# Attention on one core: the tensor engine's work regrouped from one step to two

### What is the reference?

```python
q_bits = (np.einsum('bhsd,dk->bhsk', q, proj) > 0)        # 6 bits, the same for k
mask = q_bucket[:, :, :, None] == k_bucket[:, :, None, :]
scores = np.where(mask, scale * np.matmul(q, k.transpose(0, 1, 3, 2)), -1e9)
attn = np.exp(scores - np.max(scores, axis=-1, keepdims=True))
attn = attn / (np.sum(attn, axis=-1, keepdims=True) + 1e-09)
return np.matmul(attn, v)
...
# then a layer with g = h * tanh(log1p(exp(h))), then 8 experts mixed by a normalised gate
```

### Which lines change?

Every engine's loop now goes over two steps at a time. TensorE takes the scores of both coming steps, the first step's transposes, a third of the values, and the second step's transposes. The values come once in each two steps, as before, but between the transposes. The queries' bits of the next pair come after step 5 of a pair instead of after step 6, and the keys' bits stay after step 7; their places in the item sequence follow. VectorE and ScalarE are ordered to match.

```diff
--- before.py
+++ after.py
@@ -145,10 +145,10 @@
         if n < 2:
             return 2 + n
         pair, s = divmod(n - 2, PS)
-        return 4 + 14 * pair + s + ((s > 6) + (s > 7) if pair + 1 < PAIRS else 0)
+        return 4 + 14 * pair + s + ((s > 5) + (s > 7) if pair + 1 < PAIRS else 0)
 
     def bits_item(pair, side):
-        return side if pair == 0 else 4 + 14 * (pair - 1) + (7, 9)[side]
+        return side if pair == 0 else 4 + 14 * (pair - 1) + (6, 9)[side]
 
     def pair_scored(pair):
 
@@ -332,19 +332,21 @@
                 last = pe.transpose(out_ps[(c + 1) % 2][:, t * P:(t + 1) * P], rows, ident[:, :])
             last.then_inc(recips_ready, 1)
 
-        def step(n):
+        def two_steps(n):
             pair, s = divmod(n, PS)
             w, i = divmod(n, CS)
             if n + 2 < STEPS:
                 scores(n + 2)
-            if w >= 1 and i in (1, 3, 5):
+                scores(n + 3)
+            turn(n)
+            if w >= 1:
                 values(w - 1, i // 2)
-            turn(n)
-            if w >= 1 and i == 3:
+            turn(n + 1)
+            if w >= 1 and i == 2:
                 reciprocals(w - 1)
+            if s == 4 and pair + 1 < PAIRS:
+                bits(pair + 1, 0)
             if s == 6 and pair + 1 < PAIRS:
-                bits(pair + 1, 0)
-            if s == 7 and pair + 1 < PAIRS:
                 bits(pair + 1, 1)
 
         pe.wait_ge(proj_ready, 3)
@@ -357,8 +359,8 @@
         bits(0, 1)
         scores(0)
         scores(1)
-        for n in range(STEPS):
-            step(n)
+        for n in range(0, STEPS, 2):
+            two_steps(n)
 
         pe.wait_ge(x_lo_ready, PAIRS // 2)
         pe.wait_ge(items_used, score_item(STEPS - 1) + 1)
@@ -431,19 +433,21 @@
             dve.tensor_tensor(o_norm[:, cols], out_ps[c % 2][:, 0:HS], inv_sb[:, :], ALU.mult)\
                .then_inc(normed, 1)
 
-        def step(n):
+        def two_steps(n):
             pair, s = divmod(n, PS)
             w, i = divmod(n, CS)
             if n + 2 < STEPS:
                 clamp(n + 2)
+                clamp(n + 3)
+            move_right(n)
             if w >= 2 and i == 0:
                 normalise(w - 2)
-            move_right(n)
             if w >= 1 and i == 0:
                 invert(w - 1)
+            move_right(n + 1)
+            if s == 4 and pair + 1 < PAIRS:
+                query_bits(pair + 1)
             if s == 6 and pair + 1 < PAIRS:
-                query_bits(pair + 1)
-            if s == 7 and pair + 1 < PAIRS:
                 key_bits(pair + 1)
 
         dve.memset(eps_col[:, :], EPS).then_inc(eps_set, 1)
@@ -527,23 +531,25 @@
             act.wait_ge(normed, 2 * pair + 2)
             act.activation(x_slice(x_hi, pair), o_norm[:, :], ACT.Copy).then_inc(x_hi_ready, 1)
 
-        def step(n):
+        def two_steps(n):
             pair, s = divmod(n, PS)
             w, i = divmod(n, CS)
             if w >= 1 and i == 0:
                 add_eps(w - 1)
             move_left(n)
-            if w >= 1 and i == 1:
-                spread(w - 1)
             if n + 2 < STEPS:
                 exponentials(n + 2)
-            if n + 3 == STEPS:
+                exponentials(n + 3)
+            move_left(n + 1)
+            if w >= 1 and i == 0:
+                spread(w - 1)
+            if n + 4 == STEPS:
                 act.preload_act_table_set("mish")
             if w >= 1 and i == 4:
                 move_recips(w - 1)
-            if w >= 3 and w % 2 == 1 and i == 1:
+            if w >= 3 and w % 2 == 1 and i == 2:
                 x_high((w - 3) // 2)
-            if s == 7 and pair + 1 < PAIRS:
+            if s == 6 and pair + 1 < PAIRS:
                 query_mask(pair + 1)
 
 
```

### Where does the old version spend its time?

How to read it: one execution, slowest core, us unless ns; L and a number is a source line. 1 busy time by engine, 2 the same in 40 slices (tenths; PEclk the granted TensorE clock), 3 DMA queues, 4 the chain that set the end, 5 groups by cost and what they waited for, 6 DMA issues and landing times.

```text
span 1526.4 us, 19789 instructions
## 1 busy us (share of the span) xinstructions
PE 1507.1 (99%) x7737; PEld 1301.5 (85%) x7737; DVE 711.9 (47%) x1255; ACT 557.0 (36%) x1031; POOL 560.8 (37%) x419
## 2 busy tenths in 40 slices
PE   8999999999999999999999999999999999999999
PEld 7777776888888888889988998899988998899888
DVE  7677765111122366644544444445444454444444
ACT  6777776444454432224222232222322322223221
POOL 4553463544444435233152241431513315224140
PEclk9999999999999999999999999999999999999999
DMA  4222121332221101010110110101101011011011
GB/s 159 68 89 94 63 77 70 124 97 97 97 97 55 58 14 56 0 56 17 40 56 1 55 44 13 56 1 56 56 1 55 16 40 56 1 56 43 14 35 63
DMA packets 35501, 81.83 MB, mean 54 GB/s; under 512 B 4176, under 2 KB 6352, under 8 KB 35408
## 3 DMA queue, kind: packets, MB, share of 16 engines
q1 hardware_dynamic: 35408, 80.56, 16.4%
HBM read 74.65 MB, written 3.15 MB: 51 GB/s over the span
## 4 chain that ended last, share of the span: by engine, by line
PE 97%; DVE 2%; issue 1%; ACT 0%; DMA 0%; SPq 0%
PE ps L1000 11%; PE ps L999 11%; PE ps L998 11%; PE wide_ps L930 10%; PE wide_ps L932 10%; PE wide_ps L931 10%; PE ps L319 4%; PE ps L304 4%; PE wide_ps L588 3%; PE ps L641 3%; PE wide_ps L587 3%; PE ps L640 3%; PE wide_ps L589 3%; PE ps L642 3%; PE wide_ps L271 2%; PE wide_ps L272 2%
## 5 line engine op out<-in xcount | busy, mean ns | idle before, releaser
L1000 PE MATMUL ps<-w_lo,ge_hi 128*128 128x512 f32 x768 | 300.2, 391 | 0.0
L999 PE MATMUL ps<-w_hi,ge_lo 128*128 128x512 f32 x768 | 299.9, 391 | 0.0
L998 PE MATMUL ps<-w_hi,ge_hi 128*128 128x512 f32 x768 | 299.6, 390 | 0.0
L877 POOL TENSOR_TENSOR w_lo<-stage_a,w_hi 128x512 fp32r<-128x512 f32 x64 | 63.8, 1017 | 513.9 <-ACT w_hi L1087 513.9
L1270 DVE SCALAR_TENSOR_TENSOR out_sb<-ps,route,out_sb 128x512 f32<-128x512 f32 x168 | 126.1, 751 | 228.4 <-PE ps L1000 228.4
L1127 ACT ACTIVATE ge_hi<-c 128x384 fp32r<-128x384 f32 x192 | 96.9, 526 | 295.7 <-DVE c L1232 166.2
L1000 PEld LDWEIGHTS ps<-w_lo,ge_hi 128*128 128x128 f32 x768 | 144.1, 188 | 30.3
L999 PEld LDWEIGHTS ps<-w_hi,ge_lo 128*128 128x128 f32 x768 | 144.2, 188 | 28.6
L998 PEld LDWEIGHTS ps<-w_hi,ge_hi 128*128 128x128 f32 x768 | 144.3, 188 | 28.2
L930 PE MATMUL wide_ps<-xa_hi,w_hi 128*128 128x384 f32 x448 | 150.4, 336 | 0.4 <-ACT t L1118 0.4
L932 PE MATMUL wide_ps<-xa_hi,w_lo 128*128 128x384 f32 x448 | 150.1, 335 | 0.0
(11 more groups left out here) (162 smaller groups left out, 2995.2 us busy)
## 6 DMA issues: line engine op xcount, KB each, us to landing
staged<-slices SPq DMA_DIRECT2D x44, 512.0 KB, 3.6
stage_a<-slices SPq DMA_DIRECT2D x32, 512.0 KB, 5.2
stage_b<-slices SPq DMA_DIRECT2D x64, 256.0 KB, 2.8
q_raw<-q_t SPq DMA_DIRECT2D x16, 384.0 KB, 3.1
k_raw<-k_t SPq DMA_DIRECT2D x16, 384.0 KB, 4.0
v_sb<-v_p SPq DMA_DIRECT2D x16, 192.0 KB, 2.5
out<-out_sb SPq DMA_DIRECT2D x12, 256.0 KB, 2.0
q_mask<-q_st SPq DMA_DIRECT2D x14, 192.0 KB, 3.0
```

The source lines that it names most:

```text
L998: pe.matmul(bank, ge_hi[:, f, rows], w2_hi[:, f, :], start=(f == 0), stop=False)
L999: pe.matmul(bank, ge_lo[:, f, rows], w2_hi[:, f, :], start=False, stop=False)
L1000: last = pe.matmul(bank, ge_hi[:, f, rows], w2_lo[:, f, :], start=False, stop=(f == 3))
```

### How fast was the old version?

| what | before |
|---|---|
| time, median of 3 | 1529.52 us |
| profiled execution: its own time | 1528.44 us |
| profiled execution: its span | 1526.4 us |
| TensorE matmuls busy | 1507.1 us (99%) |
| VectorE / ScalarE / GpSimd busy | 711.9 / 557.0 / 560.8 us |
| chain that ended last, by engine | PE 97%, DVE 2%, issue 1% |

### Did it help?

The edit cost 0.78% of the run time.

The changed kernel takes 1541.03 us (median of 6 runs, 1539.31 to 1542.36), the kernel before 1529.33 us in its 6 runs: a ratio of 1.0078, 95% interval 1.0068 to 1.0089. That is 11.7 us slower, twice what was predicted.

What follows compares the result with a forecast made beforehand. The prediction took TensorE's own order to bound the attention. From 1529.5 us it took off 4 for fewer changes of kind and added 8.6 for waits at the bits and 1 for the first chunk: about 1535 us, range 1529 to 1540.

Steps and rivals of the forecast that it cites:

- The waits behind the bits: TensorE's second scores directly behind the keys' and queries' bits wait for VectorE's comparisons: 1.2 us more in each of 7 pairs, 8.6 us.
- The gain of 4 us from fewer changes of kind: TensorE's attention loop: each two steps lose one change of matmul kind, 0.09 us in some 46 double steps, about 4 us.
- The first chunk: Start of the attention, with no values between its transposes: should lose another 1 us.
- The strongest way to the other side: Transposes-to-values on TensorE is free, doubling the gain to 8 us, and waits are half as long: about 1526.5 us; faster 0.13.

### Why was the prediction right in direction and half in size?

The prediction said 1535 us; 1541.03 us was measured against 1529.33 us before. The main cause of the loss is the one that it named: TensorE's two groups of scores now stand directly behind the hash bits, in a sequence of two PSUM buffers, and the second scores must wait until VectorE has read the bits. With the keys' bits alone moved ahead of a third of the values the changed kernel fell from 1541.03 to 1529.90 us. With the queries' bits moved up too, and GpSimd's splitting of the coming heads put early enough to serve them, it fell to 1524.38 us, and a pair of heads from 31.66 to 29.37 us.

- **The waits behind the bits, predicted at 8.6 us, measured at 9.7 us.** The step: an item of the sequence needs the one two before it to be read, so the second scores wait out VectorE's comparisons. It was sound. The keys' comparisons took 1.96 us and the queries' 1.02 us, and the second scores started 2.21 and 1.35 us after the first, against forecasts of 2.22 and 1.28. A pair grew by 1.41 us instead of the predicted 1.2: behind each wait the first score matmul needed 0.28 us to the next one (105.61 to 105.89) instead of 0.17, since no weights had been loaded ahead; twice 0.11 us is what the forecast lacked. Six pairs make 8.5 us; ahead of them lies one more queries' wait, 0.72 us, and behind them a longer keys' wait, 0.5 us.
- **The gain of 4 us from fewer changes of kind: it did not exist.** This is the step that failed. The prediction took the one change that no row priced, from transposes to values, for as dear as that from scores to values, 0.09 us, and put nothing in its sum for the case that it is dearer. The trace after has 0.75 us for six transposes ahead of values and 0.57 us for six ahead of scores, so it costs 0.18 us, just the two changes of 0.09 us that it replaced. A double step took 4.30 us before and 4.29 to 4.32 us after.
- **The first chunk, predicted at 1 us, measured at about 2.6 us.** This term had the right reason and too small a size, without a row behind it. The stretch from the first to the second comparison of keys, in which this chunk lies, grew by 3.3 us, of which 0.72 us is a queries' wait. With no values between them, the second transposes of a double step waited 0.34 us for ScalarE's move and 0.19 us for VectorE's, and each of the three double steps took 3.66 us instead of 2.77. With four of the chunk's six steps done one at a time again, the stretch fell by 2.4 us, 0.7 us of it ahead of the first transposes, where the granted clock was 1.00 in that run and 0.50 in the changed kernel.
- **The sum.** 9.7 + 0 + 2.6 makes 12.3 us in the traces, and the medians say 11.7 us. The prediction had 8.6 - 4 + 1 = 5.6 us. Of the 6.7 us between, 4.0 are the missing gain, 1.6 the first chunk and 1.1 the waits. With no gain the prediction's own sum would have been about 1539 us.
- **The strongest way to the other side, a free change from transposes to values with waits half as long, did not come.** The change was dear instead of free and the waits were whole.

The early place of the queries' bits is not part of the cause: in the kernel before, with single steps, the same move alone took 1529.91 us against 1529.16, a ratio of 0.9997 to 1.0016. Nor is the new order on VectorE and ScalarE in the steady part: with the second scores put back behind the first transposes and that order kept, a pair took 30.36 us, as much as with the queries' bits alone moved up in the kernel before. In the first chunk that order does cost time once the scores are apart: there VectorE's clamp of the second scores held up the transposes by 1.2 us, three times, and the kernel took 1534.82 us.

What stays open: why the change from transposes to values costs twice that from scores to values. The runs show the price, not its cause.

### What carries over to other kernels?

When work is grouped to change kind less often, look at every item that goes through the same few buffers: two items back to back behind one that another engine reads slowly turn that engine's whole time into a wait, and other work between them hides it. Price each new neighbourhood of the order from rows of its own, and where none exists, let the range hold the case that nothing is gained. When a wait is taken away, ask which engine comes next: here GpSimd's splits had less than 1 us of slack, and with both bits moved up and no more slack given to them a pair took 31.34 us instead of 31.66, where 29.37 us was within reach.

### What did the runs show of the hardware?

The change of TensorE from one kind of matmul to another costs time that no busy share shows, and it depends on the pair: scores to transposes about nothing, transposes to scores 0.09 us, scores to values 0.09 us, transposes to values 0.18 us. The rows of weight loads of the kernel after show of the last one that the values' first load does not run ahead of its matmul but starts with it, at 120.40:

```profile
119.48 0.75 PEld L304 LDWEIGHTS ps<-ident,prob 128*128 128x128 f32 x6
...
120.40 0.20 PEld L319 LDWEIGHTS ps<-p_turned,v_sb 128*64 128x64 f32 x4 [0.17 <-issue]
```

The values are the only matmuls of the attention with 64 columns of weights, all others have 128. The Trainium skill, in "TensorEngine Tiling (Array Packing)", section "Key Properties", says that a change of the tiling mode drains TensorE. The starts agree with it: values begin only 0.07 us before the row of the matmul ahead ends, behind scores (107.56 + 0.33 = 107.89 against 107.82) as behind transposes (115.36 + 0.82 = 116.18 against 116.11), and so do transposes behind values (107.82 + 1.51 = 109.33 against 109.26), while scores begin 0.25 us before the end of the transposes ahead (106.38 + 0.82 = 107.20 against 106.95). The ends of these rows are modelled, and that the drain is the mechanism was not tested apart; the 0.09 us from transposes to scores, both with 128 columns, is not covered by that sentence.

A wait costs more than its idle time. In the kernel after the weight load of the released matmul starts only with the release:

```profile
129.97 0.19 PEld L271 LDWEIGHTS wide_ps<-k_hi,q_st 128*128 128x128 f32 x1 [0.81 <-DVE q_bits L395]
```

So that matmul needs 0.28 us to the next one (129.97 to 130.25) instead of 0.17 us. And the idle time counts from the end of the row ahead, 0.34 us after its start at 129.14, where the next score matmul could have started after 0.17 us. That makes 0.49 + 0.17 + 0.11 = 0.77 us for an idle time of 0.49 us; taking the queries' wait away, with the keys' wait already gone, shortened a pair by 0.72 us.
